# Sliding-window attention feeding two expert layers: dense weights in strips, first chunk's x prepared in attention, V loaded per job

### What does this kernel compute?

```python
# attention: a query sees itself and the 63 keys before it
scores = (q @ k.T) / sqrt(64)
scores = where((i - j >= 0) & (i - j < 64), scores, -1e9)
attn = exp(scores - max(scores)); attn /= sum(attn) + 1e-9
x = (attn @ v).transpose(0, 2, 1, 3).reshape(2304, 512)
# dense gated layer
xn = x / sqrt(mean(x * x) + 1e-6) * rms_g
g = xn @ w_gate
y = (g * sigmoid(g) * (xn @ w_val)) @ w_out
# experts: each token goes to the one with the largest logit
logits = y @ w_gate2
gate = 1 / (sum(exp(logits - max(logits))) + 1e-9)
out[t] = gate[t] * (relu(y[t] @ w1[e]) @ w2[e])     # e = argmax(logits[t])
```

### What was edited?

The weights come in an order in which each strip of 256 hidden columns, and each quarter of w_out, is contiguous; eight strips (of twelve) and the first quarter of w_out are loaded in attention, the rest while the last unit runs. POOL splits six strips in attention and everything else behind it, in an order that follows the first chunk's use. The first chunk's x is loaded, squared, and scaled in attention (on POOL, no longer on DVE and ACT), and its high and low parts are made during the last unit. The reciprocals of the softmax sums and the product `hid` live in PSUM. V is loaded in three pieces, one for each job, each issued when the job of the same number two units before has been done. The last products of attention are interleaved on PE with the first gate and value products.

```diff
-            def load_v(n, u):
-                sp.wait_ge(o_ready, done(JOBS * (n - 1)))
-                sp.dma_start(vt[u][:].rearrange("p j c -> p (j c)"),
-                             vW[bass.ds(n, 1)].rearrange("a p s -> p (a s)")).then_inc(v_in[u], 16)
+            def load_v(n, u, b):
+                sp.wait_ge(o_ready, done(JOBS * (n - 2) + b + 1))
+                sp.dma_start(vt[u][:, windows(b), :].rearrange("p j c -> p (j c)"),
+                             vW[bass.ds(n, 1), :, windows(b), :].rearrange("a p j c -> p (a j c)")
+                             ).then_inc(v_in[u][b], 16)
...
# POOL
-            for n in range(2, UNITS):
-                lay_out_q(n)
-                if 0 <= n - 3 < 2 * F // STRIP - 2:
-                    split_strip(n - 3)
-                if n >= UNITS - 2:
-                    square(0, (0, 1) if n == UNITS - 2 else (2, 3))
-            split_strip(2 * F // STRIP - 2)
-            split_strip(2 * F // STRIP - 1)
-            pool.wait_ge(w_in[2], 16)
-            for k in range(KD):
-                split_dense(2 * F // STRIP + k, raw[2][:, k, :], ...
+            def scale_first(k):
+                pool.wait_ge(rrms_ready, done(1))
+                g.tensor_tensor(xc[:, k, :], xc[:, k, :], rms[:], ALU.mult).then_inc(xn_scaled, 1)
+                pool.wait_ge(xn_scaled, 2 * k + 1)
+                g.tensor_scalar(xc[:, k, :], xc[:, k, :], gvec[:, k:k + 1], 1.0, ALU.mult, ALU.mult).then_inc(xn_scaled, 1)
+            def split_first(k):
+                pool.wait_ge(xn_scaled, 2 * k + 2)
+                g.tensor_scalar(xn_hi[0][:, k, :], xc[:, k, :], 1.0, 1.0, ALU.mult, ALU.mult).then_inc(xn_rounded, 1)
+                pool.wait_ge(xn_rounded, k + 1)
+                g.tensor_tensor(xn_lo[0][:, k, :], xc[:, k, :], xn_hi[0][:, k, :].bitcast(F32), ALU.subtract).then_inc(xn_ready, 1)
...
+            strip_at = {5: 0, 6: 1, 7: 2, 8: 3, 9: 4, 12: 5}
+            square_at = {10: (0, 1), 11: (2, 3)}
+            scale_at = {14: (0, 1), 15: (2, 3)}
+            pool.wait_ge(small_in, 32)
             for n in range(2, UNITS):
                 lay_out_q(n)
+                if n in strip_at:
+                    split_strip(strip_at[n])
+                if n in square_at:
+                    square(0, square_at[n])
+                for k in scale_at.get(n, ()):
+                    scale_first(k)
+            pool.wait_ge(s_ready, done(STEPS - JOBS))
             for k in range(KD):
+                split_first(k)
+            split_wo(0)
+            split_wo(1)
+            for m in (6, 7):
+                split_strip(m)
+            square(1)
+            split_wo(2)
+            for m in (8, 9, 10, 11):
+                split_strip(m)
+            split_wo(3)
...
# PE
-            with pe.Fori(1, UNITS // 2) as pair:
+            with pe.Fori(1, MS_PAIR) as pair:        # MS_PAIR = 6
+                pair_of_units(pair)
             mean_squares(0, 0)
+            with pe.Fori(MS_PAIR, UNITS // 2) as pair:
+                pair_of_units(pair)
...
+            def attention_end(c, par):
+                last_T(0)
+                last_weighted(0)
+                pe.wait_ge(exp_ready, done(STEPS))
+                half_gate(c, 0, par, *gv_weights[0])
+                last_T(1)
+                last_weighted(1)
+                last_T(2)
+                last_weighted(2)
+                half_gate(c, 0, par, *gv_weights[1])
+                last_weighted(3)
...
# DVE
             def normalize(j, u, b):
                 blocks = slice(b * BPJ, (b + 1) * BPJ)
                 dve.wait_ge(exp_ready, done(j + 1))
-                nc.vector.reciprocal(rden[u][:, blocks], den[u][:, blocks]).then_inc(rden_ready, 1)
+                rden = ps[:, T_BANK + (JOBS * u + b) % 2, RDEN_AT:RDEN_AT + BPJ]
+                nc.vector.reciprocal(rden, den[u][:, blocks]).then_inc(rden_ready, 1)
                 dve.wait_ge(rden_ready, done(j + 1))
                 nc.vector.tensor_tensor(pr[u][:, blocks, :], pr[u][:, blocks, :],
-                                        rden[u][:, blocks].unsqueeze(2).to_broadcast([P, BPJ, KEYS]),
-                                        ALU.mult).then_inc(p_ready, 1)
+                                        rden.unsqueeze(2).to_broadcast([P, BPJ, KEYS]), ALU.mult).then_inc(p_ready, 1)
...
+            def job(j, i, u, b):
+                row_max(j, u, b)
+                copy_pt(*job_before(j, i, T_LAG))
+                normalize(*job_before(j, i, 1))
...
-                nc.vector.tensor_tensor(hid[:], silu[:], ps[:, V_BANK + f % 2, 0:CH], ALU.mult).then_inc(h_ready, 1)
+                hid = ps[:, V_BANK + f % 2, 0:CH]
+                nc.vector.tensor_tensor(hid, silu[:], hid, ALU.mult).then_inc(h_ready, 1)
                 dve.wait_ge(hi_ready, done(i))
                 dve.wait_ge(h_used, done(i - 2))
-                nc.vector.tensor_tensor(h_lo[f % 2][:], hid[:], h_hi[f % 2][:].bitcast(F32),
+                nc.vector.tensor_tensor(h_lo[f % 2][:], hid, h_hi[f % 2][:].bitcast(F32),
                                         ALU.subtract).then_inc(lo_ready, 1)
...
# ACT: the square root of the first chunk stands in attention, before the units 12 to 15
             root(0, 0)
+            with act.Fori(MS_PAIR, UNITS // 2) as pair:
+                pair_of_units(pair)
```

More of the change, by code:

```diff
@@ L53 @@
 STRIP = 2 * P
+NSTRIP = F // STRIP
+FPS = STRIP // P
 NCH = N // CH
@@ L79 @@
 G_BANK, V_BANK, Y_BANK, MISC = 0, 2, 4, 7
+RDEN_AT = BPJ * P
 RANK_BANK, COUNT_BANK, TABLE_BANK, GATE_BANK = 3, 4, 5, 6
@@ L84 @@
 MS_AT, XN_AT = 7, KF - KD
+MS_PAIR = 6
 def ms_event(c):
@@ L141, in build @@
         low_at = r.at
-        raw = [r.take(f"raw{i}", KD, F) for i in range(3)]
+        raw = [r.take(f"raw{i}", NSTRIP, KD, STRIP) for i in range(2)]
+        raw_out = r.take("raw_out", KF, D)
         low = Region(low_at)
-        Wg_lo, Wv_lo = low.take("Wg_lo", KD, F, dt=F32R), low.take("Wv_lo", KD, F, dt=F32R)
+        Wg_lo, Wv_lo = low.take("Wg_lo", NSTRIP, KD, STRIP, dt=F32R), low.take("Wv_lo", NSTRIP, KD, STRIP, dt=F32R)
         Wo_lo = low.take("Wo_lo", KF, D, dt=F32R)
-        Wg_hi, Wv_hi = r.take("Wg_hi", KD, F, dt=F32R), r.take("Wv_hi", KD, F, dt=F32R)
+        Wg_hi, Wv_hi = r.take("Wg_hi", NSTRIP, KD, STRIP, dt=F32R), r.take("Wv_hi", NSTRIP, KD, STRIP, dt=F32R)
         Wo_hi = r.take("Wo_hi", KF, D, dt=F32R)
@@ L157, in build @@
         xo = [r.take(f"xo{u}", S) for u in range(2)]
-        xo_end = r.at
+        ident_r = r.take("ident_r", P, dt=F32R)
+        nmax = [r.take(f"nmax{u}", NBLK) for u in range(2)]
+        first_at = rb.at + 4 * TPC * D
+        assert r.at <= first_at
+        r = Region(first_at)
         qraw = [r.take(f"qraw{u}", S) for u in range(2)]
-        qbd = [r.take(f"qbd{u}", NBLK, P) for u in range(2)]
-        kt = [r.take(f"kt{u}", S) for u in range(2)]
-        k_end = r.at
+        qbd0, kt0 = r.take("qbd0", NBLK, P), r.take("kt0", S)
+        even_end = r.at
+        r = Region(first_at + 2 * 4 * KD * CH)
+        qbd, kt = [qbd0, r.take("qbd1", NBLK, P)], [kt0, r.take("kt1", S)]
         vt = [r.take(f"vt{u}", NBLK - 1, P) for u in range(2)]
-        mask, ident_r = r.take("mask", NBLK * KEYS, dt=F32R), r.take("ident_r", P, dt=F32R)
+        mask = r.take("mask", 1 + BPJ, KEYS, dt=F32R)
         mask_at = r.at
@@ L169, in build @@
         pt = r.take("pt", JOBS, BPJ * P)
-        nmax = [r.take(f"nmax{u}", NBLK) for u in range(2)]
         den = [r.take(f"den{u}", NBLK) for u in range(2)]
-        rden = [r.take(f"rden{u}", NBLK) for u in range(2)]
         a_end = r.at
@@ L180, in build @@
         xn_at = rb.at
+        assert xn_at == first_at
+        xn_hi, xn_lo = [rb.take("xn_hi0", KD, CH, dt=F32R)], [rb.take("xn_lo0", KD, CH, dt=F32R)]
+        yT_last = Region(first_at).take("yT_last", TPC, KD * P)
+        assert even_end <= rb.at and NCH % 2 == 0
         xn = [rb.take(f"xn{u}", CH) for u in range(2)]
-        xn_hi, xn_lo = [rb.take("xn_hi0", KD, CH, dt=F32R)], [rb.take("xn_lo0", KD, CH, dt=F32R)]
-        yT_last = Region(rb.at - 2 * 4 * KD * CH).take("yT_last", TPC, KD * P)
-        assert xo_end <= xn_at and rb.at <= k_end and NCH % 2 == 0
         xn_hi.append(rb.take("xn_hi1", KD, CH, dt=F32R))
@@ L187, in build @@
         sig = [rb.take(f"sig{u}", CH) for u in range(2)]
-        silu, hid = rb.take("silu", CH), rb.take("hid", CH)
+        silu = rb.take("silu", CH)
         h_hi = [rb.take(f"h_hi{u}", CH, dt=F32R) for u in range(2)]
@@ L225, in build @@
         q_in = [sem(f"q_in{u}") for u in range(2)]
-        w_in = [sem(f"w_in{i}") for i in range(3)]
-        k_in, v_in = [sem(f"k_in{u}") for u in range(2)], [sem(f"v_in{u}") for u in range(2)]
+        w_in, wo_in = [sem(f"w_in{i}") for i in range(2)], [sem(f"wo_in{m}") for m in range(KD)]
+        k_in = [sem(f"k_in{u}") for u in range(2)]
+        v_in = [[sem(f"v_in{u}_{b}") for b in range(JOBS)] for u in range(2)]
         xT_out = [sem(f"xT_out{u}") for u in range(2)]
```

(162 more changed lines are left out.)

22 lines of the change are left out of this document (9 added, 13 removed).

### What does the profiler show before the change?

How to read it: one execution, slowest core, us unless ns; L and a number is a source line. 1 busy time by engine, 2 the same in 40 slices (tenths; PEclk the granted TensorE clock), 3 DMA queues, 4 the chain that set the end, 5 groups by cost and what they waited for, 6 DMA issues and landing times.

```text
span 925.4 us, 15195 instructions
## 1 busy us (share of the span) xinstructions
PE 860.7 (93%) x4978; PEld 760.4 (82%) x4979; DVE 419.6 (45%) x647; ACT 299.8 (32%) x695; POOL 215.2 (23%) x182
## 2 busy tenths in 40 slices
PE   6778859999999999999999999985999999999994
PEld 5667749999999999999999999963788888888873
DVE  5998975253243226224322622246123554564331
ACT  4555631222222131222213121143323543543330
POOL 4967756002000200200020000015831111111100
PEclk9999979999999999999999999987999999999997
DMA  6887750002001000200200000055233554555100
GB/s 203 293 273 253 244 189 1 1 1 69 1 1 37 33 1 2 69 1 1 68 1 1 0 35 1 0 196 181 80 126 135 198 186 145 204 199 207 47 20 20
DMA packets 39565, 86.06 MB, mean 93 GB/s; under 512 B 3470, under 2 KB 12686, under 8 KB 39504
## 3 DMA queue, kind: packets, MB, share of 16 engines
q1 hardware_dynamic: 29136, 68.69, 21.5%
q0 software_dynamic: 3360, 10.23, 3.1%
q10 hardware_dynamic: 7008, 6.31, 2.2%
HBM read 71.06 MB, written 14.94 MB: 93 GB/s over the span
## 4 chain that ended last, share of the span: by engine, by line
PE 85%; DVE 5%; issue 4%; POOL 3%; DMA 2%; ACT 1%; DVEq 0%; POOLq 0%; SPq 0%; ACTq 0%
PE ps L826 25%; PE ps L827 24%; PE ps L828 24%; PE ps L962 2%; PE ps L778 2%; DMA raw<-w_out 1%; PE ps L862 1%; POOL Wo_lo L448 1%; DVE nmax L1018 1%; PE ps L798 1%; DVE pt L1034 1%; PE ps L935 1%; PE ps L773 1%; PE ps L859 1%; DMA raw<-w_gate 1%
## 5 line engine op out<-in xcount | busy, mean ns | idle before, releaser
L1087 DVE TENSOR_TENSOR silu<-sig,ps 128x384 f32<-128x384 f32 x72 | 39.9, 554 | 191.7 <-ACT sig L620 191.7
L826 PE MATMUL ps<-xn_hi,Wg_hi 128*128 128x384 f32 x288 | 102.5, 356 | 6.0 <-DVE xn_lo L1068 6.0
L828 PE MATMUL ps<-xn_hi,Wg_lo 128*128 128x384 f32 x288 | 97.6, 339 | 0.0
L827 PE MATMUL ps<-xn_lo,Wg_hi 128*128 128x384 f32 x288 | 97.5, 339 | 0.0
L826 PE MATMUL ps<-xn_hi,Wv_hi 128*128 128x384 f32 x288 | 96.6, 335 | 0.0
L827 PE MATMUL ps<-xn_lo,Wv_hi 128*128 128x384 f32 x288 | 96.5, 335 | 0.0
L828 PE MATMUL ps<-xn_hi,Wv_lo 128*128 128x384 f32 x288 | 96.4, 335 | 0.0
L626 ACT ACTIVATE h_hi<-hid 128x384 fp32r<-128x384 f32 x72 | 37.8, 525 | 160.7 <-DVE hid L1091 160.7
L828 PE MATMUL ps<-Wo_hi,h_lo 128*128 128x512 f32 x216 | 85.5, 396 | 0.0
L827 PE MATMUL ps<-Wo_lo,h_hi 128*128 128x512 f32 x216 | 85.3, 395 | 0.0
L826 PE MATMUL ps<-Wo_hi,h_hi 128*128 128x512 f32 x216 | 84.1, 389 | 0.6 <-POOL Wo_lo L448 0.6
(11 more groups left out here) (160 smaller groups left out, 1807.6 us busy)
## 6 DMA issues: line engine op xcount, KB each, us to landing
w_raw<-w SPq DMA_DIRECT2D x32, 1024.0 KB, 6.2
vt<-vW SPq DMA_DIRECT2D x16, 512.0 KB, 5.0
qraw<-qT SPq DMA_DIRECT2D x16, 288.0 KB, 4.0
kt<-kT SPq DMA_DIRECT2D x16, 288.0 KB, 4.1
xT_rows<-xo SPq DMA_DIRECT2D x16, 288.0 KB, 3.9
xc<-xT_rows SPq DMA_DIRECT2D x6, 768.0 KB, 5.8
y_rows<-ysb SPq DMA_DIRECT2D x6, 768.0 KB, 4.1
raw<-w_gate ACTq DMA_DIRECT2D x6, 512.0 KB, 4.1
```

The lines of the kernel that those rows point to most:

```text
L826: nc.tensor.matmul(out, a_hi, b_hi, start=start, stop=False)
L827: nc.tensor.matmul(out, a_hi, b_lo, start=False, stop=False)
L828: return nc.tensor.matmul(out, a_lo, b_hi, start=False, stop=stop)
L1087: nc.vector.tensor_tensor(silu[:], sig[f % 2][:], ps[:, G_BANK + f % 2, 0:CH], ALU.mult).then_inc(silu_ready, 1)
```

### What were the times without the change?

| | |
|---|---|
| Median of 3 runs | 925.97 us (924.59 to 930.6) |
| Profiled execution, span | 925.4 us |
| PE busy | 860.7 us (93%) |
| DVE, ACT, POOL busy | 419.6, 299.8, 215.2 us |
| DMA moved, 20 to 58 us | 282 GB/s |
| DMA moved, 118 to 126 us | 342 GB/s |
| Granted PE clock, 126 to 133 us and 133 to 143 us | 0.50 and 0.79 |
| PE busy, 183 to 263 us | 80.00 of 80.00 us |

### What happened to the run time?

The kernel now needs 2.5% less time.

| | before | after |
|---|---|---|
| Median, device us | 926.31 (924.59 to 930.6) | 904.25 (902.41 to 907.79) |
| Profiled execution, span | 925.4 | 900.7 |
| Start of the last row maximum of attention | 116.84 | 105.56 |
| Start of the first product of y | 143.29 | 118.96 |
| DVE busy | 419.6 | 379.8 |

The ratio after to before is 0.9753, 95% interval 0.9712 to 0.9794: the kernel became faster by 2.5%. In the profiled executions the first product of y comes 24.3 us earlier and the span is 24.7 us shorter, so the whole gain lies ahead of that product. Of the 24.3 us, 11.3 lie before attention's last row maximum and 13.0 between it and the first product of y.

What follows compares the result with a forecast made beforehand. Attention was taken as bound by a chain through PE and DVE, with PE busy from 143 us to routing. Gains of 14 + 3 + 12 less 2 for new contention gave 27 us, so 899 us, 889 to 911.

Steps and rivals of the forecast that it cites:

- Units with splits: Attention units while POOL splits weights: from 7.4 us to about 5.9 us, 1.5 us saved in each of six.
- the last unit and its tail: End of attention: loses the stretched multiplications, about 3 us saved.
- a quiet unit: Attention unit without splits: from 6.6 us to about 5.9 us, 0.6 us saved in each of nine others.
- V comes late: Attention units without splits: 6.59 us, about 1.0 us over three jobs, because V for the whole unit comes late.
- Root and reciprocal inside attention: First chunk's square root and reciprocal move into unit 12, cost some 3 us, and leave attention's end, worth the same or more.
- Attention as a whole: All of attention: 14 us saved over fifteen units, 3 us at the last unit and tail; some 3 us cost in unit 12.
- new contention: A deduction of 2 us from the summed gain.
- Behind attention: Last product with V to first of y: 18.7 us, held by late x, halved clock and w_out's split; about 12 us less.
- POOL behind attention: POOL's remaining splits, about 50 us, spread over the first chunk, stay ahead of PE's seven us a block.
- The strongest way to a slower kernel: First chunk: late splits and transfers make PE wait and lower its clock, some 30 us lost, about 930 us; slower 0.02.

### Why was the prediction right, and where its sum was wrong?

The forecast was 899 us, 889 to 911, from a gain of 27 us; 904.25 us was measured, a gain of 22.1 us. The direction and the place were right; how the gain comes about was mis-sized in two terms, one too small by some 8 us and one too large by some 8 us. That the total came near is in part luck.

**The main cause.** In the kernel before, the multiplication of the softmax weights by their reciprocals on DVE (VectorE) read both inputs from SBUF, the memory in which the weights lie too, and was held while POOL (GpSimd) subtracted to split weights: it took up to 2.7 us in place of 0.55 us. The change writes the reciprocals into PSUM, the memory that receives TensorE's products. That alone, put into the kernel before (with the copy of the transposed weights ahead of the multiplication), takes the kernel from 929.5 us to 901.27 us, ratio 0.9714 (0.9684 to 0.9744); the whole change gives 0.9753 (0.9712 to 0.9794). The multiplication's mean over 48 jobs falls from 1,058 to 554 ns, 24 us of DVE's time, and DVE paced attention: between 50 and 66 us, where POOL splits weights, it was idle for 0.7 us. The new place of the copy has only a small part in it: where the reciprocals were put back into SBUF and the copy left ahead, two units with two held multiplications still took 14.22 us, against 14.75 us before and 11.2 us at the pace of jobs that are not held.

**Units with splits.** The forecast saw the mechanism, but gave the contention 1.5 us for each of six units and 3 us for the last unit and its tail, 12 us. With the reciprocals alone in PSUM (and the copy ahead), attention's last row maximum moves from 116.84 to 97.20 us, 19.6 us. This is the first term that was mis-sized: ten units of the kernel before hold a split, and the forecast gave the full price to six of them and the 0.6 us of a quiet unit to the other four; it also ended the units at 5.9 us, where that kernel runs a unit in 5.6 us for long stretches.

**V comes late.** The forecast put the 1.0 us by which a quiet unit exceeded three jobs down to V as one transfer, and gave V in pieces 0.6 us for each of nine units, 5.4 us. This is the second. For the unit that it read, the reading may be right: PE waited 0.92 us before the product with V at 100.64 us, 7.8 us after that V was issued (92.80 us). But such waits came to 1.4 us in all of attention. And the pieces cost more than that: with V as one transfer again and the rest of the change in place, the last row maximum came 2.6 us earlier and the kernel took 899.77 us, less than the 904.25 us with pieces (the intervals of the ratios overlap). PE then waited 1.9 us for K in place of 6.6 us. Over all kernels here that have the reciprocals in PSUM, PE waited 5.6 to 7.6 us for K with V in pieces and 1.2 to 1.9 us with V whole. How the pieces make K late is open.

**Root and reciprocal inside attention.** About 3 us were forecast. One job around them takes 5.14 us in place of 1.87 us (row maxima at 83.17 and 88.31 us), 3.3 us more: right. With the root, the reciprocal and the scaling behind attention again, the last row maximum came 4.2 us earlier.

**Attention as a whole.** Forecast: 17 us less its added 3 us; measured: 11.3 us to the last row maximum. The PSUM reciprocals alone would have given 19.6 us, and the other parts gave 8.4 us back: 2.6 us with V in pieces, 4.2 us with the first chunk's x in attention, if the two add up, and 1.6 us that were not told apart. The forecast had 2 us for new contention.

**Behind attention.** Forecast: 12 us saved between the last product with V and the first of y, 14.0 us measured. The causes named were the late x, the halved clock and w_out's split. The last was no wait for split weights, whose first quarter was done at 132.25 us, 11 us ahead of the first product of y at 143.29 us; that product came 0.1 us behind the low part of the hidden product (139.82 us, 3.37 us long). POOL's splitting of w_out held DVE's subtractions for the low part of x (5.51 us for two) and of the hidden product, and so made x later, with PE's clock at 0.50 from 126 to 133 us. When x was put behind attention again in the changed kernel, the same subtractions took 2.4 us each and 11 us were lost. In the kernel before with the reciprocals in PSUM, x is still made behind attention, but w_out lands after x is done, the subtractions take 0.56 us, and the first product of y follows the last row maximum in 20.0 us: 6.6 us more than the 13.4 us after the change, which is less than the 8.4 us that attention is shorter there.

**Why so large a change ends where four lines do.** The parts are not additive. With the reciprocals in SBUF the rest of the change, the copy's new place included, is worth 1.9% (909.22 us); with them in PSUM nothing that can be told from zero. The likely reason, argued and not tried apart, is that the rest takes POOL's splits out of attention, and that once the reciprocals are in PSUM splits there no longer cost DVE anything. The early x together with V in one transfer, as in the kernel before, took 899.77 us, ratio 0.9693 (0.9651 to 0.9736), which cannot be told from the 0.9714 of the reciprocals alone.

**POOL behind attention.** The forecast that its remaining splits stay ahead of PE held: the last ends at 155.9 us, and PE is busy 40.00 of 40.00 us from 125 to 165 us. The strongest way to a slower kernel did not come about.

### What carries over to other kernels?

When DVE and GpSimd work at the same time, compare the longest and the shortest of one DVE instruction of the same shape: 2.45 us beside 0.55 us means that it is held, and a look at POOL's timeline says by what. Moving one small input to PSUM can end it, and should be tried before work is moved about. When a change has several parts, put the cheapest alone into the kernel before: parts that cure the same wait do not add up. And before a transfer is cut in pieces, add up the waits that it is blamed for: here they were 1.4 us, and in the kernels with pieces PE waited longer for another transfer.

### What did the runs show that was not expected?

An input of three values for each partition is enough to hold DVE's instruction until POOL's ends: begun at 51.73 us beside a subtraction of POOL from 51.41 to 53.76 us, it ended at 54.18 us. POOL is slowed in turn: its one-input rounding of 128x1024 took 1,338 ns in the mean for w_val and 1,107 ns for w_gate before, and 1,045 and 1,046 ns with only the reciprocals moved to PSUM (and the copy ahead). The subtraction of the same size hardly changed: 2,356 and 2,453 ns in the mean for w_val and w_gate before, 2,364 and 2,361 ns with the reciprocals moved.
